# Attended values in a fused attention and two-mixture kernel: from 128-column products to 64-column products in column tiles, with one copy per half tile

## The chip, the cores and the metric

The kernel runs on one core of one Trainium2 chip. The metric is the device time of one execution in microseconds (us). The engines are TensorE (PE, with its weight loads shown apart as PEld), VectorE (DVE), ScalarE (ACT), GpSimd (POOL) and SyncE (SP), which only issues transfers here. All data are fp32 where nothing else is said.

## What is computed

A local attention with block summaries feeds a mixture layer with a skip rule, and that feeds a second mixture layer with capacities. Only the first part is touched:

```python
# q, k, v: (4 batches, 8 heads, 768 tokens, 64)
k_sum = k.reshape(B, H, nb, 32, D).max(axis=3)      # 24 summaries per head
v_sum = v.reshape(B, H, nb, 32, D).mean(axis=3)
scores_l = scale * q @ k.T, kept where |i - j| < 16
scores_s = scale * q @ k_sum.T + log(32)
a = softmax(concat([scores_l, scores_s]))
attn = a @ concat([v, v_sum])                       # (4, 8, 768, 64)
x = attn.transpose(0, 2, 1, 3).reshape(3072, 512)   # heads side by side
...                                                 # two mixture layers on x
```

## The kernel before

The program is written in Bass: each engine has an instruction list of its own, in an order written out by hand, and semaphores join them (`pe.wait_ge(s.xT_a, n)` holds TensorE until the semaphore has reached n).

**Tiles.** The 3072 tokens are 24 tiles of 128 (index `t`), each of two half tiles of 64 tokens (index `g`, 48 of them, 12 to a batch). The 8 heads are 4 pairs (`HP`, index `h`). A half tile sees 96 neighbouring keys and 24 summaries, W = 120 in all. Its scores stand on 128 partitions: 64 tokens of the pair's first head, then 64 tokens of its second head.

**One half tile goes through six steps**, spread over TensorE and the others:
- `score(g)`, L912: four products, queries (block diagonal over the two heads) by keys, into bank 0 or 1.
- `mask_scores(g)`, L1437, on VectorE: scale, mask and row maximum. `exps(g)`, L1282, on ScalarE: the exponentials and their sums. `invert(g)`, L1448, on VectorE: the reciprocal of the sums. `scale(g)`, L689, on GpSimd: the product with it, recorded at L694.
- `turn_p(g)`, L926, on TensorE: four transposes of the probabilities, recorded at L932; `put_pT(g)`, L1457, on VectorE copies them to SBUF as `pT` (recorded at L1461): 120 keys on the partitions, and for each head pair 128 columns, 64 of either head.
- `attend(g)`, L935, on TensorE: for each head pair one product of the pair's values (`vwin`, 120 keys by 128 columns, two heads of 64) with its `pT` (120 keys by 128 columns), recorded at L943. The result is 128 by 128; only its two diagonal blocks of 64 by 64 belong to one head each, and the two others mix heads and are not used. Half tiles with even g write bank 4, those with odd g bank 5.
- `put_xT(g)`: the used blocks are copied to `xT_att`, the tile's result with the 512 model columns on partitions in 4 chunks. ScalarE copies the upper block of every half tile (L1301, partitions 0 to 63, semaphore `xT_a`), VectorE the lower block of every half tile (L1471, partitions 64 to 127, semaphore `xT_b`).
- Once per tile, `turn_rows(t)`, L947, turns `xT_att` into rows (transposes at L955), and `gates(t)`, L958, multiplies it with 17 columns of gate weights (L965).

**The order.** TensorE's list runs over g. In step g it holds `score(g+2)`, `turn_p(g)`, `attend(g-1)`, and after that in even steps `turn_queries` (L909) and `gates(g/2-2)`, in odd steps `turn_rows`. In six steps of each batch but the last, a transposition of keys for the next batch (`turn_k`, L898) is added. ScalarE and VectorE run over the same g: `put_xT(g-1)` comes after the exponentials, and after `put_pT(g)`. In two steps of a batch VectorE also reduces keys to block maxima (`block_max`, L1434), two operations in each of those steps.

Three waits matter: `attend(g)` waits for `put_xT(g-2)` to have emptied its bank; `turn_rows(t)` and `gates(t)` wait for both half tiles of t; `turn_p(g)` waits for GpSimd's `scale(g)`.

After the last half tile the rows are sorted by expert, gathered, and the two mixture layers follow; nothing there is touched.

Of the kernel before, what the change touches and what calls it, by code (L numbers as in the profile page):

```python
# [15 lines left out]
P = 128  # L16
# [141 lines left out]
def build(nc, q, k, v, moe_w_skip, moe_w_gate, moe_w1, moe_w2, moe2_w_gate, moe2_w1, moe2_w2, out):  # L158
    B, H, S, D = q.shape
    HP = H // 2  # L160
# [4 lines left out]
    C = DM // P  # L165
# [5 lines left out]
    HT = 2 * NT  # L171
    QH = P // 2
    NH = S // QH
    WK = QH + 2 * WINDOW
    W = WK + NB
    VR = 6
# [17 lines left out]
    with ExitStack() as ctx:  # L194
# [12 lines left out]
        bank = [ctx.enter_context(nc.psum_tensor(f"bank{i}", [P, 512], F32)) for i in range(8)]  # L207
# [50 lines left out]
        vwin = [mix[:, i * DM:(i + 1) * DM] for i in range(VR)]  # L258
        v_mean = [mix[:, VR * DM + i * 2 * D:VR * DM + (i + 1) * 2 * D].rearrange("p (g d) -> p g d", g=2)
                  for i in range(2)]  # L260
        pT = [shared[:, 512 * i:512 * (i + 1)] for i in range(2)]
        xT_att = [shared[:, 1024 + 512 * i:1024 + 512 * (i + 1)].rearrange("p (c n) -> p c n", c=C) for i in range(2)]
# [158 lines left out]
        s = Semaphores(sem)  # L421
# [459 lines left out]
        def _(pe):  # L881
            mm = nc.tensor.matmul
# [4 lines left out]
            ob = [bank[4], bank[5]]  # L887
# [47 lines left out]
            def attend(g):  # L935

                pe.wait_ge(s.pT_made, g + 1)
                pe.wait_ge(v_in[g % VR], v_ready(g))
                if g >= 2:
                    pe.wait_ge(s.xT_a, g - 1)  # L940
                    pe.wait_ge(s.xT_b, g - 1)
                for h in range(HP):
                    last = mm(ob[g % 2][:, h * P:(h + 1) * P], vwin[g % VR][0:W, h * P:(h + 1) * P],  # L943
                              pT[g % 2][0:W, h * P:(h + 1) * P], start=True, stop=True)
                last.then_inc(s.attended, 1)

            def turn_rows(t):  # L947

                pe.wait_ge(s.xT_a, 2 * t + 2)
                pe.wait_ge(s.xT_b, 2 * t + 2)  # L950
                pe.wait_ge(s.qT_made, min(t + 4, NT))
                if t:
                    pe.wait_ge(s.row_made, t)
                for c in range(C):
                    last = nc.tensor.transpose(qx[:, c * P:(c + 1) * P], xT_att[t % 2][:, c, :], ident[:, :])  # L955
                last.then_inc(s.x_turned, 1)

            def gates(t):  # L958

                pe.wait_ge(s.xT_a, 2 * t + 2)  # L960
                pe.wait_ge(s.xT_b, 2 * t + 2)
                if 0 < t < NT - 1:
                    pe.wait_ge(s.logits_made, t)
                for c in range(C):
                    last = mm(lg_last if t == NT - 1 else lg, xT_att[t % 2][:, c, :], gate_weights[:, c, :], start=(c == 0), stop=(c == C - 1),  # L965
                              skip_group_check=True)
                last.then_inc(s.gates_done, 1)
# [53 lines left out]
            for j in range(NT):  # L1021
                last = mm(ranks[:, (j + 1) * E:(NT + 1) * E].rearrange("p (j e) -> p j e", e=E), ones[:, :],
                          chosen_h[:, j:j + 1, :].to_broadcast([P, NT - j, E]), start=False,
                          stop=(j == NT - 1), skip_group_check=True)
# [6 lines left out]
            for j in range(NT):  # L1031
                if j % (NT // 2) == 0:
                    pe.wait_ge(s.phase_ready, 2 + j // (NT // 2))
                last = mm(table[:, 0:2 * SLOTS], low_hot[:, j // 2, :, j % 2],
                          ids_hot[:, :, j // 2, :, j % 2], start=(j == 0), stop=(j == NT - 1))
# [211 lines left out]
        def _(act):  # L1247
# [45 lines left out]
            def put_xT(g):  # L1293

                act.wait_ge(s.attended, g + 1)
                t = g // 2
                if t >= 2:
                    act.wait_ge(s.gates_done, t - 1)
                    act.wait_ge(s.x_turned, t - 1)
                c0 = g % 2 * QH  # L1300
                a.copy(xT_att[t % 2][0:QH, :, c0:c0 + QH],  # L1301
                       bank[4 + g % 2][0:QH, :].rearrange("p (c n) -> p c n", c=C)[:, :, 0:QH]).then_inc(s.xT_a, 1)

            def put_rows(t):
                act.wait_ge(s.x_turned, t + 1)
# [25 lines left out]
            for g in range(HT + 2):  # L1331
                kk = prepared(g)
                if kk is not None and kk % 2 == 1:
                    put_k(kk, bank[7])
                if g < PIECES // 2:
                    load_piece(1, 2 * g)
                    load_piece(1, 2 * g + 1)
                if g + 2 < HT:
                    exps(g + 2)
                if 1 <= g <= HT:  # L1340
                    put_xT(g - 1)
                if g % 2 == 0 and g // 2 + 2 < NT:
                    put_queries(g // 2 + 2)
                if g % 2 == 1 and g >= 3:
                    put_rows((g - 3) // 2)
                after = g - PIECES_AT
                if 0 <= after and after // NH + 2 < B and after % NH < PIECES:
                    if after % NH == 0:
                        act.wait_ge(s.v_mean_made, after // NH + 2)
                    load_piece(after // NH + 2, after % NH)  # L1350
                if QUARTERS_AT <= g < QUARTERS_AT + 2 * C and g % 2 == QUARTERS_AT % 2:
                    if g == QUARTERS_AT:
                        act.wait_ge(s.v_mean_made, B + 1)
                        act.wait_ge(s.k_turned, B * TB)
                    load_quarter((g - QUARTERS_AT) // 2)
# [57 lines left out]
        def _(dve):  # L1413
# [49 lines left out]
            def put_xT(g):  # L1463

                dve.wait_ge(s.attended, g + 1)
                t = g // 2
                if t >= 2:
                    dve.wait_ge(s.gates_done, t - 1)
                    dve.wait_ge(s.x_turned, t - 1)
                c0 = g % 2 * QH  # L1470
                v_.tensor_copy(xT_att[t % 2][QH:P, :, c0:c0 + QH],  # L1471
                               bank[4 + g % 2][QH:P, :].rearrange("p (c n) -> p c n", c=C)[:, :, QH:P]
                               ).then_inc(s.xT_b, 1)

            def copy_logits(t):
                dve.wait_ge(s.gates_done, t + 1)
# [106 lines left out]
            for g in range(HT + 2):  # L1583
                kk = prepared(g)
                if kk is not None and kk % 2 == 0:
                    put_k(kk, bank[7])
                if g + 2 < HT:
                    mask_scores(g + 2)
                if g + 1 < HT:
                    invert(g + 1)  # L1590
                if g < HT:
                    put_pT(g)
                if 1 <= g <= HT:
                    put_xT(g - 1)
                if g % 2 == 0 and g >= 4:
                    copy_logits(g // 2 - 2)
                if JUDGE_AT <= g < JUDGE_AT + JUDGE_STEPS:
                    if g == JUDGE_AT:
                        dve.wait_ge(s.consts_pool, CONSTS + 1)
                        v_.memset(chosen_h[:, NT, :], 0.0)  # L1600
                    link(judge_step(g - JUDGE_AT, 0, JUDGED))
                if g // NH + 1 < B and g % NH in (6, 7):
                    block_max(g // NH + 1, g % NH * 2 - 12)
                    block_max(g // NH + 1, g % NH * 2 - 11)
# [306 lines left out]
```

## Time and profile before

| | |
|---|---|
| time, median of 3 runs | 801.42 us (798.04 to 802.64) |
| span of the profiled execution | 800.3 us |
| TensorE busy | 736.2 us, 92% of the span |
| VectorE, ScalarE, GpSimd busy | 361.2, 218.0, 186.2 us |
| first and last start of an attended-values product (L943) | 29.7 and 192.9 us |

The profile gives the execution's span, from the first to the last instruction, and no other time for that execution; the span stands 1.1 us below the median of the runs, so the two are read as the same. A busy TensorE is not TensorE at its peak, since matmuls are pipelined and their ends are modelled: the distance from one start to the next says what a product costs. One fp32 product appears as two matmul records, each with its own weight load; a transpose appears as one.

### The profile page before, as it was taken

What the parts mean: (1) busy time and instruction counts of PE and PEld (TensorE: products, weight loads), DVE (VectorE), ACT (ScalarE), POOL (GpSimd) and SP (SyncE); (2) the same over time, 40 slices, a digit from 0 to 9 for tenths busy, and PEclk for the clock granted to TensorE, in tenths of its full rate; (3) what the DMA queues carried; (4) which work ended last, traced back from release to release, by engine and by line L of the source; (5) the groups of instructions that cost most, each with busy time, mean ns of one, the idle gap of its engine ahead of it and who ended that gap; (6) DMA issues with size and microseconds to landing.
All of it is one profiled execution on the core that took longest, in us unless ns stands there. A gap on an engine that the chain in (4) does not pass through costs nothing.

```text
span 800.3 us, 14033 instructions
## 1 busy us (share of the span) xinstructions
PE 736.2 (92%) x4630; PEld 515.3 (64%) x4630; DVE 361.2 (45%) x1482; ACT 218.0 (27%) x685; POOL 186.2 (23%) x248
## 2 busy tenths in 40 slices
PE   4799999998799999997259999999999999999995
PEld 3789999998776787675246455555555546455552
DVE  3568787977411211123775637366363644600000
ACT  3567888884011111111001021111111111121210
POOL 7355656632111111111010201102020020220001
PEclk7889999998899999999569999999999999999999
DMA  9889988677593528601051705216070340751001
GB/s 226 205 170 217 242 210 185 150 223 219 214 355 115 225 103 314 274 8 9 1 182 70 265 26 212 79 43 233 13 259 31 111 167 14 264 219 71 26 1 39
DMA packets 130483, 119.89 MB, mean 150 GB/s; under 512 B 95874, under 2 KB 95874, under 8 KB 130240
## 3 DMA queue, kind: packets, MB, share of 16 engines
q1 hardware_dynamic: 115312, 87.71, 35.6%
q10 hardware_dynamic: 9360, 15.47, 6.4%
q0 software_dynamic: 5760, 16.03, 5.7%
q8 instruction: 32, 0.52, 0.3%
q14 instruction: 19, 0.16, 0.1%
HBM read 105.95 MB, written 16.50 MB: 153 GB/s over the span
## 4 chain that ended last, share of the span: by engine, by line
PE 83%; DVE 7%; DMA 3%; issue 2%; SPq 2%; POOL 1%; ACTq 1%; ACT 0%; POOLq 0%; DVEq 0%
PE bank L1199 21%; PE bank L1214 21%; PE bank L1080 9%; PE bank L1097 9%; PE bank L943 4%; PE bank L922 4%; PE bank L1132 3%; PE bank L932 2%; PE bank L965 2%; PE bank L1161 1%; DMA weights<-in_v 1%; DVE scratch L1434 1%; PE bank L1060 1%; PE bank L955 1%; PE bank L909 1%
## 5 line engine op out<-in xcount | busy, mean ns | idle before, releaser
L1214 PE MATMUL bank<-weights,scratch 128*128 128x512 f32 x384 | 175.2, 600 | 0.0
L1199 PE MATMUL bank<-scratch,weights 128*128 128x384 f32 x512 | 174.9, 493 | 0.1
L1199 PEld LDWEIGHTS bank<-scratch,weights 128*128 128x128 f32 x512 | 93.1, 189 | 62.1 <-issue 7.7
L1214 PEld LDWEIGHTS bank<-weights,scratch 128*128 128x128 f32 x384 | 69.6, 190 | 70.7 <-issue 68.4
L1290 ACT ACTIVATE scratch<-shared,neg_max 128x120 f32<-128x120 f32 x192 | 73.4, 384 | 33.5 <-DVE neg_max L1445 26.9
L1396 ACT ACTIVATE scratch<-bank 128x384 f32<-128x384 f32 x64 | 31.4, 491 | 150.7 <-PE bank L1199 150.7
L694 POOL TENSOR_TENSOR scratch<-scratch,row_inv 128x480 f32<-128x480 f32 x48 | 47.3, 986 | 79.0 <-DVE row_inv L1455 78.6
L1080 PEld LDWEIGHTS bank<-mix,weights 128*128 128x128 f32 x512 | 60.5, 196 | 5.4 <-issue 5.4
L1080 PE MATMUL bank<-mix,weights 128*128 128x128 f32 x512 | 61.4, 278 | 1.8 <-DVE mix L1682 1.8
L859 POOL DMA_INDIRECT out<-scratch,idx x24 | 24.8, 1034 | 148.3 <-ACT scratch L1402 146.5
L1097 PE MATMUL bank<-weights,mix 128*128 128x512 f32 x128 | 58.2, 597 | 0.0
L922 PE MATMUL bank<-scratch 128*128 128x120 f32 x384 | 55.3, 291 | 0.1
L1402 ACT COPY scratch<-bank 128x512 f32<-128x512 f32 x24 | 14.1, 587 | 151.2 <-PE bank L1214 151.2
L943 PE MATMUL bank<-shared,mix 120*128 120x128 f32 x384 | 51.7, 278 | 2.1 <-DVE shared L1461 2.1
L922 PEld LDWEIGHTS bank<-scratch 128*128 128x128 f32 x384 | 50.0, 204 | 0.2 <-issue 0.2
L1445 DVE CUSTOM_DVE_ANT_0 shared<-bank,scratch 128x120 f32<-128x120 f32 x192 | 42.6, 278 | 15.0 <-PE bank L922 12.9
L943 PEld LDWEIGHTS bank<-shared,mix 120*128 120x128 f32 x384 | 47.5, 195 | 2.3 <-DVE shared L1461 2.3
L1799 DVE TENSOR_TENSOR mix<-iota_keys,mix 128x1524 bf16<-128x1524 bf16 (+1 forms) x56 | 45.2, 850 | 1.0
L1132 PEld LDWEIGHTS bank<-mix 128*128 128x128 bf16 x840 | 26.6, 99 | 27.3 <-DVE mix L1799 10.2
L844 POOL COPY idx<-token_list 128x3 int32 (+1 forms) x7 | 1.3, 184 | 174.3 <-DVE token_list L1772 168.0
L1132 PE MATMUL bank<-mix 128*128 128x8 bf16 x840 | 28.3, 167 | 12.7 <-DVE mix L1799 8.4
L1097 PEld LDWEIGHTS bank<-weights,mix 128*128 128x128 f32 x128 | 23.1, 190 | 23.0 <-issue 23.0
(249 smaller groups left out, 944.3 us busy)
## 6 DMA issues: line engine op xcount, KB each, us to landing
weights<-in_moe_w SPq DMA_DIRECT2D x20, 2048.0 KB, 8.3
scratch<-in_moe_w SPq DMA_DIRECT2D x8, 2048.0 KB, 16.0
weights<-in_moe_w ACTq DMA_DIRECT2D x16, 512.0 KB, 5.2
mix<-in_v SPq DMA_DIRECT2D x40, 192.0 KB
rows<-row SPq DMA_DIRECT2D x24, 264.5 KB, 3.4
scratch<-in_q SPq DMA_DIRECT2D x24, 256.0 KB, 4.5
weights<-in_k SPq DMA_DIRECT2D x21, 256.0 KB, 5.2
weights<-in_v ACTq DMA_DIRECT2D x24, 192.0 KB, 4.2
```

What stands on the lines that cost most here:

```text
L694: nc.gpsimd.tensor_tensor(out=x, in0=x, in1=inv, op=ALU.mult).then_inc(s.p_scaled, 1)
L922: last = mm(sc[g % 2][:, h * W:(h + 1) * W], qbd[g // 2 % 2][:, h, g % 2, :], kwin[b % 2][:, h, n, :], start=True, stop=True)
L943: last = mm(ob[g % 2][:, h * P:(h + 1) * P], vwin[g % VR][0:W, h * P:(h + 1) * P], pT[g % 2][0:W, h * P:(h + 1) * P], start=True, stop=True)
L1080: last = mm(o, w1_sb[at_][:, c, f * P:(f + 1) * P], xT1[:, c, :], start=(c == 0), stop=(c == C - 1), skip_group_check=True)
L1097: last = mm(yb[:, :], hT1[:, f, :], w2_sb[at_][:, f, :], start=(f == 0), stop=(f == FC - 1))
L1132: last = mm(counts[:, 0:E], reach[:, j // 2, :, j % 2], cand_h[:, j, :], start=(j == 0), stop=(j == NT - 1), skip_group_check=True)
L1199: last = mm(hb2[f % 2][:, 0:CAP], w1_sb[odd][:, c, f * P:(f + 1) * P], xT2[odd][:, c, :], start=(c == 0), stop=(c == C - 1), skip_group_ch ...
L1214: last = mm(yb2[c % 2][:, :], hT2[odd][:, f, c * P:(c + 1) * P], w2_sb[odd][:, f, :], start=(f == 0), stop=(f == FC - 1), skip_group_check ...
L1290: a.activation(probs[g % PR][:, h, :], masked[g % 2][:, h, :], ACT.Exp, bias=neg_max[:, g % 2, h:h + 1], scale=-1.0, accum_out=row_sum[:, ...
L1396: a.activation(hT2[odd][:, f, :], bank[3 + f % 2][:, 0:CAP], ACT.Relu).then_inc(s.hidden2_s, 1)
L1445: v_.tensor_tensor_reduce(masked[g % 2][:, h, :], bank[g % 2][:, h * W:(h + 1) * W], m, -SCALE, FAR, ALU.add, ALU.min, neg_max[:, g % 2, h ...
L1799: ins = v_.tensor_tensor(out=reach[:, a_:b_, 0:wide_r, :], in0=iota_keys[:, 0:wide_r, :].rearrange("p (o k) s -> p o k s", o=1).to_broadca ...
```

## The change

Each head gets a product of its own: 64 columns of values (stationary) by 64 columns of probabilities (moving). The first head of a pair writes PSUM partitions 0 to 63, the second 64 to 127, so the two use different column tiles of TensorE's array. The result is dense: 128 partitions by 4 x 64 columns, with no unused blocks. So one copy empties a bank: ScalarE takes the even half tiles (bank 4), VectorE the odd ones (bank 5). `attend(g)` waits only for the engine that empties its bank, and the counts in the waits of `turn_rows` and `gates` halve.

```diff
@@ TensorE
-                    pe.wait_ge(s.xT_a, g - 1)
-                    pe.wait_ge(s.xT_b, g - 1)
+                    pe.wait_ge((s.xT_a, s.xT_b)[g % 2], g // 2)
                 for h in range(HP):
-                    last = mm(ob[g % 2][:, h * P:(h + 1) * P], vwin[g % VR][0:W, h * P:(h + 1) * P],
-                              pT[g % 2][0:W, h * P:(h + 1) * P], start=True, stop=True)
+                    for x in range(2):
+                        c0 = h * P + x * QH
+                        last = mm(ob[g % 2][x * QH:(x + 1) * QH, h * QH:(h + 1) * QH], vwin[g % VR][0:W, c0:c0 + QH],
+                                  pT[g % 2][0:W, c0:c0 + QH], start=True, stop=True)
                 last.then_inc(s.attended, 1)
...
-                pe.wait_ge(s.xT_a, 2 * t + 2)
-                pe.wait_ge(s.xT_b, 2 * t + 2)
+                pe.wait_ge(s.xT_a, t + 1)
+                pe.wait_ge(s.xT_b, t + 1)
@@ ScalarE
-                c0 = g % 2 * QH
-                a.copy(xT_att[t % 2][0:QH, :, c0:c0 + QH],
-                       bank[4 + g % 2][0:QH, :].rearrange("p (c n) -> p c n", c=C)[:, :, 0:QH]).then_inc(s.xT_a, 1)
+                a.copy(xT_att[t % 2][:, :, 0:QH],
+                       bank[4][:, 0:HP * QH].rearrange("p (c n) -> p c n", c=C)).then_inc(s.xT_a, 1)
...
-                if 1 <= g <= HT:
+                if g % 2 == 1 and g <= HT:
                     put_xT(g - 1)
@@ VectorE
-                c0 = g % 2 * QH
-                v_.tensor_copy(xT_att[t % 2][QH:P, :, c0:c0 + QH],
-                               bank[4 + g % 2][QH:P, :].rearrange("p (c n) -> p c n", c=C)[:, :, QH:P]
-                               ).then_inc(s.xT_b, 1)
+                v_.tensor_copy(xT_att[t % 2][:, :, QH:P],
+                               bank[5][:, 0:HP * QH].rearrange("p (c n) -> p c n", c=C)).then_inc(s.xT_b, 1)
...
-                if 1 <= g <= HT:
+                if g % 2 == 0 and 2 <= g <= HT:
                     put_xT(g - 1)
```

How the instructions stand, in three places. On TensorE, in one even step inside the attention, before (one program row per fp32 product):

```order
L932 MATMUL bank<-ident,scratch 120x128 x3
L943 MATMUL bank<-shared,mix 128x128 [waits xT_a,xT_b,v_in5,pT_made]
L943 MATMUL bank<-shared,mix 128x128 x3
L909 MATMUL bank<-ident,scratch 128x128 [waits row_made,qT_made,q_in2]
L909 MATMUL bank<-ident,scratch 128x128 x3
```

and with the change:

```order
L932 MATMUL bank<-ident,scratch 120x128 x3
L944 MATMUL bank<-shared,mix 64x64 [waits xT_b,v_in5,pT_made]
L944 MATMUL bank<-shared,mix 64x64 x7
L909 MATMUL bank<-ident,scratch 128x128 [waits row_made,qT_made,q_in2]
L909 MATMUL bank<-ident,scratch 128x128 x3
```

Nothing changes places: four products became eight of a quarter of the area, between the same transposes, with one wait less.

On ScalarE, two steps (an odd one that ends in the copy of a row, L1308, then an even one that ends in two copies of queries), before:

```order
L1290 ACTIVATE scratch,row_sum<-shared,neg_max 128x120 [waits masked_made] x3
L1301 COPY shared<-bank 64x4x64 [waits x_turned,gates_done,attended]
L1308 COPY row<-bank 128x512 [waits stored1,x_turned]
L1260 DMA weights<-in_v 96x512
L1290 ACTIVATE scratch,row_sum<-shared,neg_max 128x120 [waits masked_made,inv_made,p_turned]
L1290 ACTIVATE scratch,row_sum<-shared,neg_max 128x120 [waits masked_made] x3
L1301 COPY shared<-bank 64x4x64 [waits x_turned,gates_done,attended]
L1279 COPY scratch<-bank 64x8x64 [waits scored,q_turned]
```

and with the change:

```order
L1291 ACTIVATE scratch,row_sum<-shared,neg_max 128x120 [waits masked_made] x3
L1301 COPY shared<-bank 128x4x64 [waits x_turned,gates_done,attended]
L1308 COPY row<-bank 128x512 [waits stored1,x_turned]
L1261 DMA weights<-in_v 96x512
L1291 ACTIVATE scratch,row_sum<-shared,neg_max 128x120 [waits masked_made,inv_made,p_turned]
L1291 ACTIVATE scratch,row_sum<-shared,neg_max 128x120 [waits masked_made] x3
L1280 COPY scratch<-bank 64x8x64 [waits scored,q_turned]
```

The copy of the even step is gone; that of the odd step spans 128 partitions with the same 256 elements on each.

On VectorE, an odd step (no logits are copied at its end), before and with the change:

```order
L1455 RECIPROCAL row_inv<-row_eps 128x4 [waits row_chain]
L1461 COPY shared<-bank 120x512 [waits attended,p_turned]
L1471 COPY shared<-bank 64x4x64 [waits x_turned,gates_done,attended]
L1445 ISA shared,neg_max<-bank,scratch 128x120 [waits probs_made,scored]
L1445 ISA neg_max 128x1
```

```order
L1455 RECIPROCAL row_inv<-row_eps 128x4 [waits row_chain]
L1461 COPY shared<-bank 120x512 [waits attended,p_turned]
L1445 ISA shared,neg_max<-bank,scratch 128x120 [waits probs_made,scored]
L1445 ISA neg_max 128x1
```

Here VectorE goes from `put_pT` straight to the next masks; in even steps it keeps one copy, of 128 partitions.

## Rows read from the trace of the kernel before

**Rows 1.** The page: span, and TensorE's granted clock in 40 slices.
```profile
span 800.3 us, 14033 instructions
PEclk7889999998899999999569999999999999999999
```

**Rows 2.** Busy time by stretch: steady attention, and one tile without keys (PE, PEld, DVE, ACT, POOL, clock, DMA).
```profile
63.00:195.00 132.00, 129.31 (x1149) 127.27 (x1148) 106.41 (x550) 105.24 (x407) 71.19 (x84) 1.00 0.82 206
107.50:113.70 6.20, 6.20 (x59) 6.20 (x58) 4.59 (x28) 5.72 (x22) 2.38 (x3) 1.00 0.76 170
```

**Rows 3.** Chain that ended last, within that tile: start us, us, engine, line, records.
```profile
107.53 0.89 PE bank L943 x8
108.42 0.44 PE bank L955 x4
108.86 0.89 PE bank L922 x8
...
111.52 0.80 PE bank L965 x8
```

**Rows 4.** Line 943, from 53 to 196 us: shortest, median and longest record.
```profile
L943 PE MATMUL bank<-shared,mix x344: 273/275/275, 54.5 to 192.9; 120*128 120x128 f32 x172
```

**Rows 5.** Timeline of TensorE, second mixture: a product of 31 rows, one of 127.
```profile
453.64 1.45 PE L1214 MATMUL bank<-weights,scratch 128*128 128x512 f32 x3
455.02 0.17 PE L1137 MATMUL bank<-mix,ones 31*128 31x8 bf16 x1
455.12 1.13 PE L1214 MATMUL bank<-weights,scratch 128*128 128x512 f32 x2
...
471.22 1.13 PE L1199 MATMUL bank<-scratch,weights 128*128 128x384 f32 x3
472.20 0.17 PE L1137 MATMUL bank<-mix,ones 127*128 127x8 bf16 x1
472.23 1.21 PE L1199 MATMUL bank<-scratch,weights 128*128 128x384 f32 x3
```

**Rows 6.** Page, costliest groups: mean ns of one record of these two lines.
```profile
L1214 PE MATMUL bank<-weights,scratch 128*128 128x512 f32 x384 | 175.2, 600 | 0.0
L1199 PE MATMUL bank<-scratch,weights 128*128 128x384 f32 x512 | 174.9, 493 | 0.1
```

**Rows 7.** Timeline: GpSimd's scaling and the transposes that wait for it, three half tiles.
```profile
111.06 0.99 POOL L694 TENSOR_TENSOR scratch<-scratch,row_inv 128x480 f32<-128x480 f32 x1 [1.74 <-DVE row_inv L1455]
113.14 0.60 PE L932 MATMUL bank<-ident,scratch 128*120 128x128 f32 x4
...
114.61 0.98 POOL L694 TENSOR_TENSOR scratch<-scratch,row_inv 128x480 f32<-128x480 f32 x1 [2.56 <-DVE row_inv L1455]
115.79 0.60 PE L932 MATMUL bank<-ident,scratch 128*120 128x128 f32 x4
...
129.06 0.99 POOL L694 TENSOR_TENSOR scratch<-scratch,row_inv 128x480 f32<-128x480 f32 x1 [3.56 <-DVE row_inv L1455]
130.10 0.65 PE L932 MATMUL bank<-ident,scratch 128*120 128x128 f32 x4
```

**Rows 8.** Chain that ended last, at the block maxima of one batch.
```profile
98.73 0.80 DVE scratch L1434
...
102.26 0.43 DVE shared L1471
```

**Rows 9.** Chain at the lower clock, early in the attention.
```profile
50.45 1.71 PE bank L943 x8
```

**Rows 10.** Groups by line from 63 to 195 us: the copies, on 64 and on 128 partitions.
```profile
L1279 ACT COPY scratch<-bank 64x512 f32<-64x512 f32 x36 | 20.9, 580 | 0.2
L1471 DVE COPY shared<-bank 64x256 f32<-64x256 f32 x41 | 17.5, 428 | 2.5 <-PE bank L943 1.3
L1301 ACT COPY shared<-bank 64x256 f32<-64x256 f32 x41 | 14.7, 358 | 3.7 <-PE bank L943 3.2
L1308 ACT COPY row<-bank 128x512 f32<-128x512 f32 x20 | 11.6, 580 | 0.1
```

More of the change, by code:

```diff
@@ L958, in gates @@
             def gates(t):
-                pe.wait_ge(s.xT_a, 2 * t + 2)
-                pe.wait_ge(s.xT_b, 2 * t + 2)
+                pe.wait_ge(s.xT_a, t + 1)
+                pe.wait_ge(s.xT_b, t + 1)
                 if 0 < t < NT - 1:
```

## Prediction

> **What bounds the kernel now.** I read the page first, for the span and the granted clock [rows 1]; then the busy time by stretch, to see which engine limits the attention; then the chain that ended last inside that stretch; then single lines and short timelines for the prices.
>
> Only the attention is touched, so its stretch decides. From 63 to 195 us TensorE is busy 129.31 of 132.00 us at a granted clock of 1.00, the upper of its two levels (2.4 GHz); VectorE is busy 106.41 and ScalarE 105.24 us [rows 2]. A tile without key transposes takes 6.20 us: TensorE is busy all of it, ScalarE 5.72 [rows 2]. So TensorE bounds the steady part, but ScalarE stands close behind it. The chain agrees: inside that tile it runs from one TensorE group to the next [rows 3]. The reader is to see what each group costs there: 0.89 us for the attended values (L943, 4 products in 8 records), 0.89 for scores, 0.44 for four transposes. The gates show something else: 8 records with only 17 moving columns still take 0.80 us, 0.100 each [rows 3], against 0.111 for L943. A product that narrow can't be bound by its columns, so 0.100 us is what loading 128 fp32 weight columns costs. In L943, load (0.100) and stream (0.111) nearly balance.
>
> From 53 to 196 us there are 344 records of L943, 43 half tiles [rows 4]; 43 x 0.89 = 38.3 us of TensorE's path.
>
> Three stretches, one in each batch but the last, are not bound by TensorE: at the block maxima the chain runs through VectorE [rows 8].
>
> **The change part by part.**
>
> *Products.* Each half tile issues 8 products, 16 records instead of 8, each with half the weight columns and half the moving columns. No row shows a fp32 product of 64 by 64 columns, nor two column tiles at once. Bounds from the nearest rows: if both prices halve with the width and the two tiles run one after the other, 16 x 0.0555 = 0.89 us, as before. If they run side by side, half of it, 0.445 us. If a record costs 0.100 us whatever its width, as the narrow gates do, 16 x 0.100 = 1.60 us. I take 0.445: the two heads of a pair share no columns, no results and no weights, and the stream price is plainly one of columns.
>
> *Entering and leaving the column tiles.* The products stand between 128-column transposes. The nearest rows are products with few rows inside the second mixture [rows 5]. Three L1214 products and one of 31 rows span 455.12 - 453.64 = 1.48 us; the three alone, at a distance of (1.45 - 0.60)/2 = 0.425, 1.275 (0.60 is one record [rows 6]). So 0.205 goes before the next product, and that one's successor starts 1.13 - 0.60 = 0.53 later, 0.105 more than 0.425: 0.31 us in all. With 127 rows: 472.23 - 471.22 = 1.01, less three times (1.13 - 0.493)/2 = 0.32, is 0.055; after it two distances of (1.21 - 0.493)/2 = 0.36, 0.08 more: 0.13 us [rows 5, 6]. The small product itself is in both, so using a part of the array and going back costs 0.31 - 0.13 = 0.18 us. I take 0.18 per half tile; the ends are 0 (the neighbours hide it) and 0.31. The Trainium skill (TensorEngine Tiling (Array Packing), Tiling Modes) says that changing the tiling mode, not just the tile, drains TensorE, which speaks against this change; the trace agrees in sign, if the 31-row product is such a tile, which no row states.
>
> So a group comes to 0.445 + 0.18 = 0.625 us, 0.265 less than 0.89. The Trainium skill (TensorE: Matmul & The Clock Gate, Part 3) gives 2.38 times for three column tiles; an estimate by that ratio per tile is 0.89/1.59 + 0.18 = 0.74 us, and the sum below would be 6 us instead of 8; no run here shows it.
>
> *How much of it reaches the end.* The next thing TensorE waits for is GpSimd's scaling, a chain that starts in the scores and doesn't contain `attend`. From the end of the scaling to the transposes that use it: 113.14 - 112.05 = 1.09 us in a half step with gates, 115.79 - 115.59 = 0.20 in one with row transposes, 130.10 - 130.05 = 0.05 where keys are transposed too [rows 7]. In the last the transposes start at once, so 0.05 is the hand-over and the slacks are 1.04, 0.15 and 0. Of the 43 half tiles about 9 lie in the three VectorE stretches; of the other 34, 17 have gates and save all 0.265 (4.5 us); of the 17 with row transposes 6 have keys and save nothing, 11 save 0.15 (1.65 us).
>
> *Copies.* ScalarE's copy of 64 x 512 takes 580 ns, that of 128 x 512 also 580 [rows 10]: partitions cost nothing. So one copy of 128 partitions stays at 358 (ScalarE) and 428 ns (VectorE), and each engine loses every second one. On ScalarE that brings a tile from 5.72 to 5.36 us, which keeps it under the 5.8 of a shortened tile; it hides under TensorE and counts as nothing, but without it ScalarE's 5.72 would nearly be the next bound. On VectorE the copy on the chain at 102.26 (0.43 us) [rows 8] is in an odd step, from which it goes; each of the three stretches has one: 1.3 us.
>
> *Waits.* `attend` waits for one engine less, for a copy made a step earlier; `turn_rows` and `gates` wait for copies at least a step old. Nothing queues longer. No DMA is issued, moved or resized; the weight loads that follow the step count come earlier with the steps.
>
> *Early part.* At the lower clock (1.2 GHz) one group took 1.71 us [rows 9]; its saving doubles, 0.5 us. The few groups before it stand among waits for input and count as nothing.
>
> Sum: 4.5 + 1.65 + 1.3 + 0.5 = 8 us off the span of 800.3, so 792.3. The median of the runs is 1.1 us above that span: **793.4 us**. Behind the attention everything depends on its end and moves with it. With the unknown costs at their best (0 for the switch) it is 17 x 0.445 + 1.65 + 1.3 + 0.9 = 11.4 us, 790; if pairs overlap only by half and the switch costs 0.31, it is near nothing.
>
> **The rivals.**
>
> *Serial tiles (slower).* The two column tiles take turns: TensorE starts matmuls in program order, and a pair's two passes of the first head stand ahead of the second's. Then a group is 0.89 + 0.18 = 1.07 us, and all 34 half tiles on TensorE's path pay: 34 x 0.18 = 6.1, plus 0.4 early, less 1.3 on VectorE: 5.2 us, 807; with 0.31 for the switch 34 x 0.31 = 10.5, 811. For it: nothing in the trace ever overlaps two products. Against it: the two tiles share no columns. It decides where a group exceeds 0.89 us. Chance 0.25.
>
> *The gain is given back.* Overlap is partial, or the scaling on GpSimd, already without slack in some steps [rows 7], holds every step; that the column tiles don't come about and the products run as narrow ones in the whole array also ends here (0.89 us, no switch). A group near 0.85 us and the 1.3 of VectorE give about 800. Chance 0.18.
>
> *Width doesn't pay.* A record costs 0.100 us at any width: 1.60 + 0.18 = 1.78 us, 0.89 more than now, x 43 = 38 us: 840. Rows 3 allow it for a narrow moving side; but there the load was of full width. The Trainium skill (TensorE: Matmul & The Clock Gate, Part 3) says that weight loads overlap running products only where the row groups differ, and here both heads use the same rows; by that load and stream add up, 16 x (0.050 + 0.0555) = 1.7 us and the same 840 as an estimate. In the whole array the trace speaks against it: in 6.20 us loads and products of the same rows are both busy 6.20 [rows 2]. Chance 0.07.
>
> *The clock.* It is 1.00 through the whole steady part [rows 2]; narrow products could let it fall to the lower level. A group took 1.71 us there [rows 9], so the attention would lengthen by tens of microseconds. Chance 0.03.
>
> **How the numbers follow.** My forecast has 0.47, the rivals 0.25, 0.18, 0.07 and 0.03. What a measurement of this kernel can tell from no change is about 0.5%, 4 us. Of the forecast's cases 0.40 lie more than 4 us below the median; with 0.02 of the second rival, faster has 0.42. Same has 0.07 of the forecast, 0.16 of the second rival and 0.05 of the first, 0.28. Slower has 0.20 of the first and the last two, 0.30. The range goes from 788 (best case and a microsecond or two of scatter) to 811 (serial tiles, dear switch); outside lie the last two rivals and some 0.08 at the edges. The forecast's own range is 788 to 799.
>
> **What would show it.** In the trace after, the start of the first record of L944 to the start of the next group should be 0.6 to 0.7 us, with records of the two heads starting nearly together; a tile without keys should take 5.8 us instead of 6.20, ScalarE and VectorE should each show 24 copies of 128 x 256 at 358 and 428 ns, and more of TensorE's waits should be for GpSimd. A group of 1.0 us or more means serial tiles; 1.6 or more means that the width doesn't pay; a granted clock of 0.50 after 63 us means the last rival. I am wrong in the mechanism if the group shortens and the attention doesn't.

## Result and the profile after

The median went from 801.62 us (8 runs, 798.04 to 802.94) to 797.14 us (8 runs, 794.37 to 799.90): a ratio of 0.9937, with a 95% interval of 0.9917 to 0.9957. That is 4.5 us less, between 3.4 and 6.7 by the interval. The forecast was 793.4 with a gain of 8; the sign and the range held, and a little over half of the gain came. The profiled execution took 797.83 us, 0.7 above that median; its span is 795.8 us, 2.0 below its own time.

The page of the kernel after, to be read beside [rows 1]:

```profile
span 795.8 us, 14663 instructions
PE 733.4 (92%) x5014; PEld 499.3 (63%) x5014; DVE 352.6 (44%) x1458; ACT 211.7 (27%) x661; POOL 186.4 (23%) x248
PEclk8799999998899999998559999999999999999998
```

TensorE's busy time fell by 2.8 us only, and the slices at the lower clock lie in part elsewhere: the early stretch has fewer, the start of the mixtures more.

The same tile without keys as in [rows 3], from the chain that ended last (start us, us, engine, line, records; the attended values are now L944, rows L956, gates L966):

```profile
103.71 0.61 PE bank L944 x16
104.33 0.59 PE bank L909 x4
...
106.69 0.44 PE bank L932 x4
107.13 0.62 PE bank L944 x16
107.75 0.59 PE bank L956 x4
...
109.70 0.61 PE bank L944 x16
```

Three readings. The group took 0.61 to 0.62 us instead of 0.89, close to the 0.625 of the forecast. But the four transposes behind it now take 0.59 each time; in [rows 3] those of L955 took 0.44. And the tile takes 109.70 - 103.71 = 5.99 us, 0.21 less than 6.20, where 5.8 was forecast: about half of the saving of 0.4.

The line itself from 29 to 196 us, beside [rows 4] (x768 records; ns of the shortest, median and longest):

```profile
L944 PEld LDWEIGHTS bank<-shared,mix x768: 132/138/231, 29.2 to 183.6; 120*64 120x64 f32 x192
L944 PE MATMUL bank<-shared,mix x768: 222/222/369, 29.2 to 183.7; 120*64 120x64 f32 x192
```

The durations say little, since the ends are modelled and records overlapped before as well (275 ns, one every 111 ns). The starts say more: in the trace they come in pairs, the records of the two heads 6 or 7 ns apart, and behind the first pair there is a pair every 58 ns. Two views of one group show it, of the records begun by 107.15 us and by 107.25 us:

```profile
107.06 0.28 PE L944 MATMUL bank<-shared,mix 120*64 120x64 f32 x2
107.06 0.39 PE L944 MATMUL bank<-shared,mix 120*64 120x64 f32 x6
```

So the products alone take 8 x 0.058 = 0.464 us, about half of 0.89.

The copies, by line from 53 to 184 us, beside [rows 10]: half as many, on twice the partitions, at nearly the old price.

```profile
L1470 DVE COPY shared<-bank 128x256 f32<-128x256 f32 x21 | 8.7, 415 | 1.1 <-PE bank L944 1.1
L1301 ACT COPY shared<-bank 128x256 f32<-128x256 f32 x21 | 7.8, 371 | 3.4 <-PE bank L944 3.0
```

**Where the time went.** Three marks split each trace: the start of the 6th group of attended values, the start of the 47th, and the end of the span. Each kernel has a second trace, from the repetition told of below.

| us | before | after | before, 2nd | after, 2nd |
|---|---|---|---|---|
| start of the 6th group | 54.47 | 50.60 | 53.65 | 51.00 |
| 6th to 47th group | 136.30 | 131.42 | 136.31 | 131.66 |
| 47th group to the end | 609.6 | 613.7 | 608.8 | 610.3 |
| span | 800.3 | 795.8 | 798.8 | 792.9 |

The middle row repeats within 0.3 us and is the change's own: 4.9 and 4.7 us less. The two other rows differ by 0.4 to 3.5 us between the two traces of one kernel.

The middle row consists of 41 distances from the start of one group to the start of the next. Two traces of one kernel agree in each of them within 0.01 us (one excepted, by 0.23), so they can be compared one by one. Three of them, at the block maxima, shrink from 4.12 to 3.42 us, 0.70 each and 2.1 together. Here is one of them, before and then after:

```profile
61.62 1.06 PE L943 MATMUL bank<-shared,mix 120*128 120x128 f32 x8
65.73 1.06 PE L943 MATMUL bank<-shared,mix 120*128 120x128 f32 x8
```

```profile
57.55 0.69 PE L944 MATMUL bank<-shared,mix 120*64 120x64 f32 x16
60.97 0.69 PE L944 MATMUL bank<-shared,mix 120*64 120x64 f32 x16
```

Before, they stood 0.57 above the 3.55 us of the other half tiles with gates and without keys; after, they are as long as those, 3.42. The other 38 distances give 2.8 us (2.5 in the second traces): 16 of them 0.12 to 0.14 each, 10 of them 0.06 to 0.09, 11 nothing, and one is 0.16 longer.

In the early part the traces of before ran partly at the lower clock; the windows from 40 to 54 us show it, before and then after (columns as in [rows 2]):

```profile
40.00:54.00 14.00, 12.11 (x79) 11.81 (x78) 6.69 (x34) 8.49 (x32) 7.85 (x7) 0.76 0.94 182
```

```profile
40.00:54.00 14.00, 12.35 (x136) 11.04 (x134) 9.32 (x46) 10.51 (x40) 10.21 (x10) 1.00 1.02 203
```

TensorE is busy as long in both and does more at a clock of 1.00. Behind the attention it is the other way round: the first tile of the first mixture and the first expert's first products of the second, with as many records in both kernels, took longer after. Before, then after:

```profile
213.29:222.63 9.34, 9.34 (x71) 9.34 (x71) 0.00 (x0) 1.07 (x2) 0.80 (x1) 0.83 0.67 240
418.60:442.10 23.50, 23.47 (x143) 14.16 (x144) 14.36 (x49) 3.44 (x7) 0.00 (x0) 1.00 0.26 91
```

```profile
204.55:215.32 10.77, 10.77 (x71) 10.77 (x71) 0.00 (x0) 1.07 (x2) 0.77 (x1) 0.71 0.82 293
411.50:436.90 25.40, 25.38 (x142) 15.07 (x143) 14.35 (x49) 3.44 (x7) 0.00 (x0) 0.92 0.21 78
```

The same work at a mean clock of 0.71 instead of 0.83, and of 0.92 instead of 1.00: 1.4 + 1.9 = 3.3 of the 4.2 us that this trace gave back behind the attention. In the kernel after, both stretches follow one in which TensorE stood idle for part of the time (busy 8.03 of the 12.55 us from 192 us, and 10.39 of the 15.00 us from 396.5 us, these at a clock of 0.50), and both begin at 1.2 GHz. The second trace gave back only 1.5 us.

### The profile page after: what moved, and what is told of

Same layout as the page of the kernel before. It is cut to its first block, busy times and chain, and to the rows that moved or that the text cites. A ratio compares the mean times of both kernels' runs of the same rounds, so it can differ in the third digit from the quotient of the medians.

```text
span 795.8 us, 14663 instructions
## 1 busy us (share of the span) xinstructions
PE 733.4 (92%) x5014; PEld 499.3 (63%) x5014; DVE 352.6 (44%) x1458; ACT 211.7 (27%) x661; POOL 186.4 (23%) x248
## 4 chain that ended last, share of the span: by engine, by line
PE 82%; DVE 7%; DMA 3%; POOL 2%; issue 2%; SPq 2%; ACTq 0%; POOLq 0%; ACT 0%; DVEq 0%
PE bank L1200 22%; PE bank L1215 21%; PE bank L1081 9%; PE bank L1098 9%; PE bank L922 4%; PE bank L1133 3%; PE bank L944 3%; PE bank L932 2%; PE bank L966 2%; PE bank L1162 2%; POOL scratch L694 1%; PE bank L909 1%; PE bank L956 1%; DMA weights<-in_v 1%; PE bank L1061 1%
## 5 line engine op out<-in xcount | busy, mean ns | idle before, releaser
L1200 PE MATMUL bank<-scratch,weights 128*128 128x384 f32 x512 | 176.8, 497 | 0.1
L1291 ACT ACTIVATION_READ_ACCUMULATOR scratch<-shared,neg_max 128x1 f32 x192 | 36.5, 190 | 0.0
L1812 DVE TENSOR_TENSOR mix<-bank,mix 127x8 bf16<-127x8 f32 (+2 forms) x35 | 5.7, 162 | 69.2 <-PE bank L1133 68.3
```

The source lines that it names most:

```text
L1200: last = mm(hb2[f % 2][:, 0:CAP], w1_sb[odd][:, c, f * P:(f + 1) * P], xT2[odd][:, c, :], start=(c == 0), stop=(c == C - 1), skip_group_ch ...
L1291: a.activation(probs[g % PR][:, h, :], masked[g % 2][:, h, :], ACT.Exp, bias=neg_max[:, g % 2, h:h + 1], scale=-1.0, accum_out=row_sum[:, ...
```

## Experiments

The first theory after the result: column tiles overlap as forecast, but entering and leaving them costs about 0.30 us per half tile instead of 0.18, and that alone is what is missing. Rivals: the gain went into waits for GpSimd or VectorE; the gain came from the copies rather than from the products; it was lost behind the attention.

**The two kernels again.**

> The kernel before, unchanged, for a second trace of its early part, its steady attention and its granted clock. If the 3.9 us that the change was ahead at its sixth attended group, and the 4.6 us that it gave back behind the attention, come from where the low-clock stretches happen to fall, then this trace differs from the first one of the kernel before by one to several us in those two parts, while its 43 groups from the sixth on again take 138 us within 1. If they belong to the change, this trace repeats the first one in all three parts within 1 us.

> The changed kernel, unchanged, for a second trace. Steady part: 133 us from the sixth to the last attended group, within 1, on either theory. Theory of the clock: the part behind the attention is shorter than in the first trace by 2 to 5 us, since the low stretch that ran 44 us into the second mixture is shorter. Theory of a real give-back (a wait behind the attention that an earlier end runs into): the part behind the attention is as long as in the first trace, within 1 us. Ratio to before 0.994 within 0.003.

Before against itself: 801.84 us, a ratio of 1.0012 (0.9990 to 1.0033). The change: 797.83 us, 0.9947 (0.9928 to 0.9966). The gain is real. Outside the steady part the two traces of before agree within 0.8 us, which by the expectation speaks for a part of the change; but the two of the change differ by 3.5 us behind the attention, as the theory of the clock had it, and a run further below whose lists are those of the change up to step 12 (pairs from step 12 on) starts its 6th group at 54.73 us instead of 50.60 and 51.00. So the outer parts scatter. What follows is therefore judged by the medians and by the 6th to 47th group.

**The order of the products.** Same products, but first the four of the one column tile and then the four of the other.

```diff
-                for h in range(HP):
-                    for x in range(2):
+                for x in range(2):
+                    for h in range(HP):
```

> The four products of the first heads, then the four of the second heads, instead of first and second in turn. If TensorE can start a product only behind the ones ahead of it and the overlap comes from neighbours in the list, the records run one after the other: a group of about 0.93 us of records (16 at 0.058) instead of 0.46, each half tile on TensorE's path 0.4 us longer, 34 of them 14 us, so 810 us. If TensorE picks freely among waiting products of both tiles, the group stays at 0.46 us and the time at 797.

Measured 807.53 us, 1.0064 (1.0038 to 1.0090); 6th to 47th group 139.92 us, 8.3 to 8.5 more than with the change. Its chain:

```profile
108.54 0.90 PE bank L944 x16
109.44 0.59 PE bank L956 x4
```

The group is back at 0.90, and the transposes behind it still take 0.59. Yet the products are not serial. The records of that group begun by 108.74 us, by 108.97 us, and all of them:

```profile
108.47 0.45 PE L944 MATMUL bank<-shared,mix 120*64 120x64 f32 x4
108.47 0.68 PE L944 MATMUL bank<-shared,mix 120*64 120x64 f32 x11
108.47 0.97 PE L944 MATMUL bank<-shared,mix 120*64 120x64 f32 x16
```

In the middle they come about twice as fast as at the start. The starts fall into two rows of eight at 58 ns each, and the second begins 0.29 us after the group's start, beside the fifth record of the first, ahead of three records that stand before it in the list. From the first start to the last it is 0.74 us; the change needs 0.46, and 16 records one after the other would need about 0.92 (a first step of 0.107 us, as in every group, and 14 of 0.058). So about three fifths of the overlap hang on neighbours in the list lying in different tiles, and the rest comes in either order. The time is that of the rival of serial tiles (807), but not its mechanism: tiles that still overlap in part and a dearer switch (next run) happen to make the same sum.

**The switch, doubled.** One extra product of 128 weight columns by 64 moving ones, whose result nothing uses, goes into each group: once ahead of the first head pair, where it stands beside transposes of the same width, and once between the second and third pair, where it forces a second way out and in.

```diff
                 for h in range(HP):
+                    if h == 0:
+                        mm(ob[g % 2][:, 256:320], vwin[g % VR][0:W, 0:P], pT[g % 2][0:W, 0:QH], start=True, stop=True)
                     for x in range(2):
```

The second kernel has `h == 2`.

> One more product per half tile, 128 weight columns by 64 moving columns in the whole array, ahead of the eight narrow ones; its result is not used. It stands next to transposes of the same mode, so it costs only itself: 2 records of 0.10 to 0.11, 0.2 us on each of about 34 half tiles, 7 us. From the sixth to the 47th attended group 138 to 139 us instead of the 131.5 of the changed kernel. This is the control for the next run.

> The same extra product, but between the fourth and the fifth narrow one, so that TensorE leaves the column tiles and comes back once more per half tile. If the 0.30 us around each group is the price of leaving and entering, it is paid twice: the 42 half tiles take some 10 us more than with the extra product ahead, 148 us. If it is a price of the group's beginning alone (a wait or an issue delay ahead of it), they take as long as with the product ahead, 138 to 139 us, within 1.

Ahead: 805.18 us, 6th to 47th group 135.83 (138 to 139 was expected). In the middle: 818.22 us and 147.96. Each is one execution, so the steady part is what counts. The extra product is in both, so the second switch alone is (147.96 - 135.83)/41 = 0.30 us per half tile. The chains, first ahead, then in the middle (L943 is the extra product, L946 the others):

```profile
108.51 0.44 PE bank L932 x4
108.95 0.17 PE bank L943 x2
109.12 0.62 PE bank L946 x16
109.74 0.59 PE bank L909 x4
```

```profile
105.55 0.38 PE bank L946 x8
105.93 0.36 PE bank L943 x2
106.29 0.38 PE bank L946 x8
106.67 0.59 PE bank L909 x4
```

Half the records (4 pairs, 0.23 us) take 0.38: every entry costs 0.15. The extra product takes 0.36 instead of 0.17, as the transposes behind a group take 0.59 instead of 0.44: every way back costs another 0.15 to 0.19. In and out is 0.30 to 0.34 us where TensorE bounds, 0.30 over all 41 half tiles. These shares go by modelled ends, but the starts agree: in the kernel after, the distances around a group that are longer than usual add up to 0.14 us on the way in and 0.16 on the way back. So the theory holds as to the price; that the price alone is what is missing does not quite hold, as the section behind the experiments shows.

**The products alone.** The four copies per tile and their waits are put back; the eight products stay.

```diff
-                    pe.wait_ge((s.xT_a, s.xT_b)[g % 2], g // 2)
+                    pe.wait_ge(s.xT_a, g - 1)
+                    pe.wait_ge(s.xT_b, g - 1)
...
-                if g % 2 == 0 and 2 <= g <= HT:
+                if 1 <= g <= HT:
                     put_xT(g - 1)
```

> The narrow products alone: both engines copy half of every result, as in the kernel before. If the gain is TensorE's alone, the time is that of the changed kernel, 797, within 1. If ridding VectorE of a copy in the odd steps carries part of it, the block maxima come back on the chain and the time is 1 to 3 us above the changed kernel, 798 to 800.

Measured 797.98 us, 0.9941 (0.9919 to 0.9962), beside 797.83 for the change on the same chip: the medians, each known to about 2 us, can't tell the two apart. The steady part can. 6th to 47th group is 133.66 us, 2.0 to 2.2 more than with the change and 2.6 less than before. Nearly all of that difference lies at the block maxima, where the three distances are 4.12 us again, as in the kernel before:

```profile
61.70 0.69 PE L945 MATMUL bank<-shared,mix 120*64 120x64 f32 x16
65.82 0.69 PE L945 MATMUL bank<-shared,mix 120*64 120x64 f32 x16
```

There VectorE's copy is on the chain again, as in [rows 8] (L1436 the maxima, L1473 the copy):

```profile
98.80 0.94 DVE scratch L1436
...
101.47 0.43 DVE shared L1473
```

In the kernel after, the chain from 97 to 103 us is TensorE's alone. So in the steady part the products bring 2.6 us, and nothing at the block maxima; that VectorE loses its copy brings the other 2.0 to 2.2. What the new copies would bring with the old products was not run.

**Fewer waits for GpSimd.** In the kernel after, the chain runs through a piece of GpSimd's other work (folding the values into means) once per batch. This run spreads it over three half tiles.

> The changed kernel, with GpSimd's last three value sums and the mean of each batch spread over three half tiles instead of one. If that bunch of 3.1 us is what holds TensorE once in each of three batches, each loses up to 0.8 us of waiting: 1 to 2.5 us less in the attention, 795 to 797 us. If TensorE alone bounds the attention there, nothing changes: 797 to 798 us.

Measured 801.36 us, 0.9971 (0.9949 to 0.9993): slower than the change. The mean is ready later, and SyncE, which waits for it to store it, has the query loads behind that wait:

```profile
84.39 0.35 SPq L519
...
84.80 5.56 DMA scratch<-in_q
...
90.49 0.63 PE bank L912 x4
```

TensorE's transposes of queries (L912) wait until 90.49. In the second and third batch, where no such wait came, the folds' own wait only moved: one distance between groups is 0.82 us shorter than in the change and the next 0.89 longer. So the folds do hold TensorE there by some 0.8 us, and spreading them this way gains nothing.

**Half the switches**, in three ways: two half tiles' values in one stay in the column tiles. First, throughout, in odd steps, with queries and rows turned one step apart from before to keep the steps even (this and the next two edits are cut to the attended values):

```diff
-                if 1 <= g <= HT:
+                if g % 2 == 1 and g < HT:
+                    if g >= 3:
+                        attend(g - 2)
                     attend(g - 1)
+                if g == HT:
+                    attend(g - 1)
```

> The attended values of two half tiles one after the other in every odd step, so that TensorE enters the column tiles 24 times instead of 48; queries are turned in the odd steps, rows in the even ones, to keep the steps alike. If the switch costs 0.30 us and TensorE bounds the steady part, 24 fewer save 5 to 7 us: steady part 125 to 127 us instead of 131.5, time 791 to 793 us. If the chain from scores over GpSimd's scaling to the next transposes takes its place, little is left: 130 us or more, 796 to 799 us.

Measured 801.65 us, 0.9995 (0.9970 to 1.0021), so nothing of the gain over before is left. Yet some tiles are shorter:

```profile
67.80 1.08 PE bank L946 x32
...
73.40 1.08 PE bank L946 x32
```

A tile without keys takes 5.60 us instead of 5.99, but most tiles with keys take 0.4 to 0.5 more. From half tile 9 to 45 the trace takes 115.8 us where the change takes 116.4, so the 4.9 us that the next expectation counts on are not there; from half tile 13 on it is 100.6 against 103.3, 2.7 less for 16 switches saved. What takes the rest back lies ahead of that: queries are needed a step earlier, while the loads bound the start, and TensorE waited 7.6 us for one of them. So the second try pairs from step 12 on only:

```diff
-                if 1 <= g <= HT:
+                if 1 <= g < G0 or G0 < g < HT and g % 2 == 1 or g == HT:
+                    if G0 < g < HT:
+                        attend(g - 2)
                     attend(g - 1)
```

> The changed kernel up to step 12; from there on two half tiles' attended values stand together in every odd step (16 products, 32 records, one entry into the column tiles and one way back for two half tiles), and queries and rows are turned one step apart from before, so that the start, which waits for query loads, is left as it is. If the switch is a price of each entry (0.3 us) and it is TensorE's path that counts, 17 switches go: about 4.6 us (the run with pairs throughout gained 4.9 us over 18 of them, from half tile 9 to half tile 45). From half tile 12 to 45 the trace should take about 4.5 us less than in the change, and the time should be near 793 us, ratio to before near 0.989. The rival: in steps with keys GpSimd's scaling and the loads of queries and keys hold TensorE anyway, and what was gained goes into waits for them; then the time stays at 797 (ratio 0.994) and the idle time of TensorE in the attention rises by as much as the busy time falls.

Measured 801.36 us, 1.0001 (0.9970 to 1.0032): the rival, in part. The waits of TensorE from 45 to 195 us:

```profile
PE bank L913 <- DMA scratch<-in_q: 7.2, 2, 4.3
PE bank L970 <- issue: 4.2, 5, 0.8
PE bank L936 <- POOL scratch L698: 3.5, 5, 0.9
```

In the change's first trace only the last line stands among its waits from 53 us on, with 3.0 us in 5. Of the 7.2 us, 2.8 fall on the query whose transposition moves one step forward at the seam (step 13), and 4.3 on one near 46 us, ahead of any pair, where the change's two traces waited 1.5 and 1.1: that part is the scatter of the early stretch. The 4.2 us stand ahead of the gates (L970), which now follow the transposes of probabilities with nothing between. The view names no releaser ("issue"), but in steps with keys TensorE also waits, ahead of `gates`, for ScalarE's copy of the turned keys (semaphore `kT_scalar`, L1282), and in all five cases that copy ends 0.10 us before the gates start:

```profile
93.32 0.58 ACT L1282 COPY scratch<-bank 128x512 f32<-128x512 f32 x1
...
94.01 1.04 PE L970 MATMUL bank<-gate_weights,shared 128*128 128x17 f32 x8 [0.84 <-issue]
```

In the change attended values and queries stand in between and cover that copy. From half tile 13 to 45 this trace takes 100.6 us too, 2.7 less than the change.

The third try moves no query, row or gate: the even half tile's products, and ScalarE's copy with them, wait for the even step.

```diff
-                if 1 <= g <= HT:
+                if g % 2 == 0 and 2 <= g <= HT:
+                    attend(g - 2)
                     attend(g - 1)
```

> The changed kernel with the attended values of both half tiles of a tile together in the even step that follows (32 records, one entry into the column tiles and one way back per tile), and ScalarE's copy of the even half moved there with them; queries, gates and rows stay in the steps where the change has them, so that no load and no wait of theirs moves, other than in the two paired runs before. Half of the switches go (24 of 48, 0.3 us each). If that price counts where TensorE bounds, the time should be some 4 us below the change, 793 to 794 us, ratio to before 0.990, and a tile without keys should take 5.6 to 5.7 us instead of 5.99. The rival: even steps become long and odd steps short, VectorE and ScalarE get the scores of two half tiles unevenly, and TensorE waits for GpSimd's scaling in the odd steps; then the time is 797 or above and the waits for the scaling rise from the 3.0 us of the change by what the switches gave.

Measured 806.15 us, 1.0052 (1.0029 to 1.0076): the rival again, and dearer. Its chain over one tile:

```profile
101.79 0.65 PE bank L932 x4
...
107.20 1.00 POOL scratch L694
...
108.24 0.65 PE bank L932 x4
```

The tile takes 108.24 - 101.79 = 6.45 us: the odd step has too little work on TensorE, and the transposes wait for VectorE's masks and GpSimd's scaling. What TensorE's transposes (L932) waited for GpSimd (us, times, longest), before from 53 to 190 us, after and here from 53 to 184 us:

```profile
PE bank L932 <- POOL scratch L694: 3.4, 7, 0.7
```

```profile
PE bank L932 <- POOL scratch L694: 3.0, 5, 0.8
```

```profile
PE bank L932 <- POOL scratch L694: 13.0, 19, 1.6
```

No version of this study beats the change clearly; the one with the old copies is the only one that the medians can't tell from it.

## Why the prediction was right in sign and short in size

**Products: right.** The two heads of a pair overlap: 0.464 us from the pairs of records against 0.445 forecast, and 0.28 more when the order takes three fifths of the overlap away. The rival of width that doesn't pay falls: by it the group would take 1.78. So does the estimate by the Trainium skill (TensorE: Matmul & The Clock Gate, Part 3), by which loads overlap running products only where row groups differ: here the 16 loads and 16 products of the same rows share 0.61 us. The rival of the clock falls too: the granted clock is 1.00 from 63 us to the end of the attention, at 184 us.

**Entering and leaving: the term that was mis-sized.** "I take 0.18 per half tile; the ends are 0 (the neighbours hide it) and 0.31." The runs show 0.30 to 0.34, the upper end. In [rows 5] it is the 31-row product's whole 0.31 that comes near, and taking the 127-row product's 0.13 off as a control made the term too small. Why the whole of it should be the price, no run here shows, and the agreement may be chance. Half of the price lies outside the group: had I judged by the group alone (0.61, as forecast), I would have found nothing wrong; it is in the transposes behind it, 0.59 for 0.44. The Trainium skill (TensorEngine Tiling (Array Packing), Tiling Modes) says that a change of the tiling mode drains TensorE. The runs agree: each round trip costs 0.30 to 0.34 us.

**What reaches the end: right in kind, smaller in size.** With the measured price a half tile can save 0.89 - 0.76 = 0.13 us, and the 28 half tiles of the forecast 3.6 us instead of 4.5 + 1.65. The traces show 2.8 and 2.5. The six half tiles with both row and key transposes save nothing, as forecast. Those with gates save 0.13 except for a few, among them the two where GpSimd folds values. Those with rows alone save 0.09 or nothing, and then their slack is used up. The half tile with rows of [rows 7], in the kernel after:

```profile
108.00 0.99 POOL L694 TENSOR_TENSOR scratch<-scratch,row_inv 128x480 f32<-128x480 f32 x1 [2.48 <-DVE row_inv L1455]
...
109.06 0.64 PE L932 MATMUL bank<-ident,scratch 128*120 128x128 f32 x4
```

The transposes start 109.06 - 108.99 = 0.07 us behind the scaling, near the hand-over of 0.05, where it was 0.20 before. So the slack that I counted is real, and GpSimd is the next bound, which shows from the other side too: moving TensorE's work from odd to even steps raised the waits for GpSimd from 3.0 to 13.0 us. But the sign that I named, "more of TensorE's waits should be for GpSimd", hardly came: 3.4 us before and 3.0 after.

**Copies: right in place, too small in size.** They cost nearly what they cost on 64 partitions. VectorE's copy left the chain at the block maxima and comes back when the copies do; that is worth 2.1 us of the steady part instead of 1.3, since the three distances fall all the way to those of other half tiles (of the nine that I counted to VectorE's stretches, these three alone were bound by it). The medians can't tell it. That 2.8 and 2.1 make up 4.9, of a forecast 6.15 + 1.3, is in part luck: one term fell short, and the other came out larger.

**Early part and the rest: not a fixed sum.** I counted 0.5 us early. The change's two traces stood 3.9 and 2.7 us ahead at the 6th group, with the clock at 1.00 there, but this is not the products' doing: with the old copies and the same products the 6th group started at 54.75 again, and with the change's own lists up to step 12, in the second paired run, at 54.73. And "behind the attention everything depends on its end and moves with it" failed: 4.2 and 1.5 us were given back there, 3.3 of the first where the clock was lower on the same work. The two nearly cancel in the first trace, and the median gain of 4.5 us is close to the steady part's 4.9.

**The rivals.** Nearest came the one in which the gain is given back (about 800): mainly by a switch that ate over half of the products' 0.43 us, and by GpSimd where the slack is used up. Serial tiles did not come about, not even with the loops exchanged; that run's 807 us has another make-up.

## What to carry to other kernels

Column tiles pay by what they overlap less what it costs to enter and leave them, so few long stays pay and many short ones between full-width work pay little: here 0.43 us was gained and 0.30 paid 48 times over. Neighbours in the instruction list should lie in different tiles: otherwise 0.28 of the 0.46 us of overlap were lost here. A median that can't tell two versions apart doesn't show that a part of the change is worth nothing: the distances between groups in the traces told 2.1 us where the medians told none. Rearranging the list to save switches is worth trying only where loads and the chain on the other engines have slack for it: three rearrangements here lost all they gained, or more.

## What the runs showed of the hardware

- fp32 products of 64 by 64 columns in two column tiles start 6 or 7 ns apart and a pair every 58 ns, if they alternate in the list. Tile by tile, a group of 16 records takes 0.90 us instead of 0.61, and even then the second tile's first record starts beside the first tile's fifth, 0.29 us after the group's start.
- Going from 128 columns to 64-column tiles and back costs 0.30 to 0.34 us, about half on entry and half on the first full-width instructions behind.
- The early part and the part behind the attention differ by 0.4 to 3.5 us between two executions of one kernel, with the stretches at a granted clock of 0.50 shorter, longer or elsewhere. A difference of one trace in these parts is no evidence on a change in the attention.
